# Wide matmuls for the large half of the hidden tokens in the endings of a three-stage transformer kernel

## The edit

In an ending the hi part of the hidden form meets both parts of the weights (hi and lo, 256 columns each) in one matmul of 512 columns that fills the whole bank; the lo part meets the hi weights in one matmul of 256 columns, added to the bank's second half. VectorE then adds both halves of the bank to the result, one after the other. Only the last tile of the last product of the last ending keeps three matmuls of 256 columns. The bank of the first product is passed on after VectorE's addition of its second half (`s_efirst`), which follows ScalarE's copy of its first half. GpSimd takes the sums for one hidden form (t4, form 6) and the four sums of token blocks for the last phase, which VectorE did.

```diff
-    ELOW_AT = [[], [], [], [0, 1, 2], [3, 4], [5, 6, 7], [8, 9, 10]]
+    ELOW_AT = [[], [], [], [], [4], [5, 6, 7], [8, 9, 10]]
...
 # GpSimd
+                if f == 6:
+                    pool.wait_ge(s_elo, EPART * (NF * e + 3) + j + 1)
+                    pool.tensor_tensor(b11, b21, b11, ALU.subtract).then_inc(s_et6, 1)
...
+            def token_sums(b):
+                p = PHASES[b][1]
+                b11, b12, b21, b22 = forms(p, 0, 0), forms(p, 0, 1), forms(p, 1, 0), forms(p, 1, 1)
+                t1, t2, t3, t4 = [xt[XHOME[b]][:, f, :, :] for f in range(4)]
...
+                pool.wait_ge(s_end, ET * 3)
+                pool.tensor_tensor(t1, b12, b11, ALU.subtract).then_inc(s_xt, 1)
+                pool.tensor_tensor(t3, b22, b12, ALU.subtract).then_inc(s_xt, 1)
+                pool.wait_ge(s_xt, 4 * b + 1)
+                pool.tensor_tensor(t2, b22, t1, ALU.subtract).then_inc(s_xt, 1)
+                pool.wait_ge(s_xt, 4 * b + 3)
+                pool.tensor_tensor(t4, b21, t2, ALU.subtract).then_inc(s_xt, 1)
             for e in range(2):
-                for f in (3, 5):
+                for f in (3, 5, 6):
                     for j in range(EPART):
                         ending_hidden_sums(e, f, j)
+                if e == 0:
+                    token_sums(ENDINGS[1])
...
 # VectorE, ending_sum
-                dve.tensor_tensor(out_tile, bank, part, ALU.add).then_inc(s_ec, 1)
+                if ending_tail(e, at_product, t):
+                    dve.wait_ge(s_etail, 1)
+                    dve.tensor_tensor(out_tile, bank[0], part, ALU.add).then_inc(s_ec, 1)
+                    return
+                dve.tensor_tensor(out_tile, bank[0], part, ALU.add).then_inc(s_ehalf, 1)
+                dve.wait_ge(s_ehalf, esum(e, what, t))
+                dve.tensor_tensor(out_tile, bank[1], out_tile, ALU.add).then_inc(s_ec, 1)
+
+            def ending_first(e, t):
+                c21 = ending_out(PHASES[ENDINGS[e]][1], 1, t)
+                dve.wait_ge(s_esnap, ET * e + t + 1)
+                dve.tensor_tensor(c21, ending_ps(0, t, 1), c21, ALU.add).then_inc(s_efirst, 1)
...
             def dve_ending(e):
                 ending_low(e, 1)
+                ending_first(e, 0)
+                ending_first(e, 1)
                 ending_low(e, 2, (0,))
+                ending_first(e, 2)
                 ending_sum(e, "c11", 0)
...
-                    if i == 2:
-                        for j in range(EPART):
-                            ending_hidden_sums(e, 6, j)
...
 # TensorE, ending
                         elif i == 0 and t == 2:
-                            pe.wait_ge(s_esnap, snaps + 1)
+                            pe.wait_ge(s_efirst, snaps + 1)
                         elif i == 1 and t < 2:
-                            pe.wait_ge(s_esnap, snaps + 2 + t)
+                            pe.wait_ge(s_efirst, snaps + 2 + t)
...
-                            w_hi, w_lo = [ew[e][EHOME[i]][:, c // 2, a, c % 2, :] for a in range(2)]
-                            pe.matmul(out_ps, h_hi, w_hi, start=first and c == 0, stop=False, skip_group_check=True)
-                            pe.matmul(out_ps, h_hi, w_lo, start=False, stop=False, skip_group_check=True)
-                            ins = pe.matmul(out_ps, h_lo, w_hi, start=False, stop=c == 2 * EPART - 1, skip_group_check=True)
+                            w_both = ew[e][EHOME[i]][:, c // 2, :, c % 2, :]
...
+                                pe.matmul(ending_bank(i, t), h_hi, w_both, start=first and c == 0, stop=False,
+                                          skip_group_check=True)
+                                ins = pe.matmul(small, h_lo, w_both[:, 0, :], start=False, stop=c == 2 * EPART - 1,
+                                                skip_group_check=True)
```

More of the change, by code:

```diff
@@ L477, in ffn_kernel, with ending_ps, ending_bank, ending_tail @@
         prT_ps = flat[:, 0:RC * P].rearrange("p (c t) -> p c t", c=RC)
-        def ending_ps(i, t):
+        def ending_ps(i, t, small):
             bank = EPRODUCTS[i][0]
-            return ps[:, BP + (ET * i + t) % 2 if bank == 0 else ((BX, BY, BZ), (BP + 2, BP + 3, BR))[bank - 1][t], 0:FF]
+            at_bank = BP + (ET * i + t) % 2 if bank == 0 else ((BX, BY, BZ), (BP + 2, BP + 3, BR))[bank - 1][t]
+            return ps[:, at_bank, small * FF:(small + 1) * FF]
+        def ending_bank(i, t):
+            bank = EPRODUCTS[i][0]
+            at_bank = BP + (ET * i + t) % 2 if bank == 0 else ((BX, BY, BZ), (BP + 2, BP + 3, BR))[bank - 1][t]
+            return ps[:, at_bank, :].rearrange("p (a n) -> p a n", a=2)
+        def ending_tail(e, i, t):
+            return (e, i, t) == (1, NF - 1, ET - 1)
         o_ps = ps[:, 6:8, 0:HB * E].rearrange("p b (h e) -> p b h e", e=E)
@@ L524, in ffn_kernel @@
         s_end, s_esnap, s_ec = sem("ending_made"), sem("ending_copied"), sem("ending_summed")
+        s_efirst, s_ehalf, s_etail = sem("ending_first_added"), sem("ending_large_summed"), sem("ending_tail_small_added")
+        s_et6 = sem("ending_hidden_t4_made")
         s_down, s_rot, s_perm, s_out = sem("down_made"), sem("down_added"), sem("down_copied"), sem("out_stored")
@@ L675, in load_ending @@
                     sp.wait_ge(s_elo, EPART * (NF * e + 5))
+                    sp.wait_ge(s_et6, EPART * (e + 1))
                 else:
@@ L960, in ending_hidden_sums @@
                 b11, b12, b21, b22 = [ending_block(i, j) for i in range(4)]
-                if f == 3:
+                if f == 6:
+                    pool.wait_ge(s_elo, EPART * (NF * e + 3) + j + 1)
+                    pool.tensor_tensor(b11, b21, b11, ALU.subtract).then_inc(s_et6, 1)
+                elif f == 3:
                     pool.wait_ge(s_elo, EPART * NF * e + j + 1)
@@ L1081, in _ @@
                 ending_weight_sums(made_at["c", j])
+            def token_sums(b):
+                p = PHASES[b][1]
+                b11, b12, b21, b22 = forms(p, 0, 0), forms(p, 0, 1), forms(p, 1, 0), forms(p, 1, 1)
+                t1, t2, t3, t4 = [xt[XHOME[b]][:, f, :, :] for f in range(4)]
+                pool.wait_ge(s_wc, 10 * (WHOLES.index(SOURCE[b]) + 1))
+                pool.wait_ge(s_wout, 2 * (WHOLES.index(SOURCE[b]) + 1))
+                pool.wait_ge(s_end, ET * 3)
[5 more added lines that the diff above has]
+                pool.tensor_tensor(t4, b21, t2, ALU.subtract).then_inc(s_xt, 1)
             for e in range(2):
-                for f in (3, 5):
+                for f in (3, 5, 6):
                     for j in range(EPART):
                         ending_hidden_sums(e, f, j)
+                if e == 0:
+                    token_sums(ENDINGS[1])
         @block.scalar
@@ L1291, in ending_high @@
                     elif f in (4, 6):
-                        act.wait_ge(s_et2, (2 * e + (4, 6).index(f)) * EPART + j + 1)
+                        act.wait_ge((s_et2, s_et6)[(4, 6).index(f)], EPART * e + j + 1)
                     act.activation(efh[e][i % 2][:, 2 * j:2 * j + 2, :], ending_part(f, j), ACT.Copy).then_inc(s_ehi, 1)
@@ L1299, in ending_copy @@
                 act.wait_ge(s_xlo, NF * (ph + 1))
-                act.activation(ending_out(PHASES[ph][1], 1, t), ending_ps(0, t), ACT.Copy).then_inc(s_esnap, 1)
+                act.activation(ending_out(PHASES[ph][1], 1, t), ending_ps(0, t, 0), ACT.Copy).then_inc(s_esnap, 1)
             def act_ending(e):
@@ L1541, in token_part @@
                         dve.wait_ge(s_xT, NT)
-                    if b == 5:
-                        dve.wait_ge(s_end, ET * 3)
-                    elif b == 3:
+                    if b == 3:
                         dve.wait_ge(s_wh, 2 * NF)
@@ L1560, in token_part @@
                     dve.wait_ge(s_xhi, form_count(b, f))
+                    if b == ENDINGS[1] and f in (3, 4):
+                        dve.wait_ge(s_xt, 4 * b + f)
                     dve.tensor_tensor(xl[XHOME[b]][:, f, :, :], (b11, b21, b22, t1, t2, t3, t4)[f],
@@ L1684, in ending_low, with ending_hidden_sum @@
                                       efh[e][i % 2][:, 2 * j:2 * j + 2, :], ALU.subtract).then_inc(s_elo, 1)
-            def ending_hidden_sums(e, f, j):
-                dve.wait_ge(s_elo, EPART * (NF * e + (2 if f == 4 else 3)) + j + 1)
+            def ending_hidden_sum(e, j):
+                dve.wait_ge(s_elo, EPART * (NF * e + 2) + j + 1)
                 dve.wait_ge(s_silu, 4 * (downs.index((ENDINGS[e], 0)) + 2 * EPART))
-                dve.tensor_tensor(ending_part(f, j), ending_part(2 if f == 4 else 1, j), ending_part(f, j), ALU.subtract)\
-                   .then_inc(s_et2, 1)
+                dve.tensor_tensor(ending_part(4, j), ending_part(2, j), ending_part(4, j), ALU.subtract).then_inc(s_et2, 1)
             def ending_sum(e, what, t):
@@ L1696, in ending_sum @@
                 c11, c12, c21, c22 = [ending_out(p, i, k * ET + t) for i in range(2) for k in range(2)]
-                x, y, z = [ending_ps(i, t) for i in (1, 3, 2)]
```

(37 more changed lines are left out.)

## What the kernel has to compute

```python
# q, k, v: (4, 8, 576, 64); keys and values are averaged over groups of 8 rows
scores = scale * q @ k_p.T; attn = softmax(scores); x = attn @ v_p
x = x as (2304, 512)                                      # tokens x model
xn = x / rms(x) * rms_g
x = (silu(xn @ w_gate) * (xn @ w_val)) @ w_out            # hidden width 1536
out = silu(x @ w_in) @ w2_out                             # hidden width 2048
```

## The kernel as it stood

| | |
|---|---|
| median of 3 runs | 858.05 us (857.81 to 858.82) |
| span of the profiled execution | 855.9 us |
| TensorE busy | 847.4 us (99%) |
| VectorE busy | 553.8 us (65%) |
| ScalarE busy | 360.1 us (42%) |
| GpSimd busy | 421.6 us (49%) |
| chain that ended last | PE 98%, DMA 1% |
| matmuls of the endings | 1008, in three groups of 336 |

### Its profile

One profiled execution on the slowest core, in us unless ns is written; L12 is line 12 of the kernel. 1 busy time (PEld: TensorE's weight loads), 2 busy tenths in 40 slices (PEclk: granted clock), 3 DMA queues, 4 the chain that ended last, 5 costly groups with the idle time before them and its releaser, 6 DMA issues.

```text
span 855.9 us, 14078 instructions
## 1 busy us (share of the span) xinstructions
PE 847.4 (99%) x5292; PEld 831.0 (97%) x5292; DVE 553.8 (65%) x835; ACT 360.1 (42%) x640; POOL 421.6 (49%) x415
## 2 busy tenths in 40 slices
PE   7999999999999999999999999999999999999998
PEld 7999999999999999999899899999999999999998
DVE  6789757876546579965654345569634798335873
ACT  4689745543221325555553222225333534134521
POOL 6898999883428480577673044280261700004300
PEclk9999999999999999999999999999999999999999
DMA  9971578778969987565779489997689748687762
GB/s 266 280 203 40 222 265 320 269 309 303 353 215 406 412 330 273 188 265 221 280 299 370 156 301 366 373 402 254 258 310 352 247 188 289 249 333 248 256 238 108
DMA packets 95203, 235.79 MB, mean 275 GB/s; under 512 B 23072, under 2 KB 69920, under 8 KB 83616
## 3 DMA queue, kind: packets, MB, share of 16 engines
q1 hardware_dynamic: 95136, 234.90, 75.7%
HBM read 164.10 MB, written 70.78 MB: 274 GB/s over the span
## 4 chain that ended last, share of the span: by engine, by line
PE 98%; DMA 1%; DVE 0%; ACT 0%; SPq 0%; issue 0%
PE ps L2028 17%; PE ps L2027 17%; PE ps L2026 17%; PE ps L2164 5%; PE ps L2163 5%; PE ps L2162 5%; PE ps L1948 4%; PE ps L2124 3%; PE ps L2123 3%; PE ps L2122 3%; PE ps L2093 3%; PE ps L2094 3%; PE ps L2092 3%; PE ps L1917 2%; PE ps L2068 2%; PE ps L2067 2%
## 5 line engine op out<-in xcount | busy, mean ns | idle before, releaser
L2026 PE MATMUL ps<-xh,wr 128*128 128x384 f32 x840 | 281.2, 335 | 0.0
L2028 PE MATMUL ps<-xh,wr 128*128 128x384 f32 x840 | 280.8, 334 | 0.0
L2027 PE MATMUL ps<-xl,wr 128*128 128x384 f32 x840 | 280.7, 334 | 0.0
L2027 PEld LDWEIGHTS ps<-xl,wr 128*128 128x128 f32 x840 | 157.7, 188 | 0.3
L2026 PEld LDWEIGHTS ps<-xh,wr 128*128 128x128 f32 x840 | 157.7, 188 | 0.3
L2028 PEld LDWEIGHTS ps<-xh,wr 128*128 128x128 f32 x840 | 157.6, 188 | 0.0
L2163 PE MATMUL ps<-ew,efh 128*128 128x256 f32 x336 | 95.1, 283 | 0.0
L2164 PE MATMUL ps<-ew,efl 128*128 128x256 f32 x336 | 95.1, 283 | 0.0
L2162 PE MATMUL ps<-ew,efh 128*128 128x256 f32 x336 | 95.1, 283 | 0.0
L1606 DVE TENSOR_TENSOR qt<-ps,qt 128x384 f32<-128x384 f32 x84 | 46.3, 556 | 49.4 <-PE ps L2028 49.4
L964 POOL TENSOR_TENSOR eh<-eh 128x768 f32<-128x768 f32 x8 | 17.2, 2170 | 122.8 <-DVE efl L1683 122.8
(11 more groups left out here) (198 smaller groups left out, 1770.3 us busy)
## 6 DMA issues: line engine op xcount, KB each, us to landing
wr<-ring_home SPq DMA_DIRECT2D x40, 1792.0 KB, 9.8
ring_home<-wr SPq DMA_DIRECT2D x20, 1792.0 KB, 8.0
ew<-ending_home SPq DMA_DIRECT2D x8, 2048.0 KB, 8.8
out_home<-wo SPq DMA_DIRECT2D x14, 1024.0 KB, 9.4
fw<-fold_home SPq DMA_DIRECT2D x8, 1536.0 KB, 7.5
ew<-out_home SPq DMA_DIRECT2D x24, 512.0 KB, 6.9
fw<-out_home SPq DMA_DIRECT2D x18, 512.0 KB, 6.5
ending_home<-eb SPq DMA_DIRECT2D x16, 512.0 KB, 10.7
```

What stands on the lines that cost most here:

```text
L2026: pe.matmul(out_ps, w_hi, x_hi, start=first and c == 0, stop=False, skip_group_check=True)
L2027: pe.matmul(out_ps, w_hi, x_lo, start=False, stop=False, skip_group_check=True)
L2028: ins = pe.matmul(out_ps, w_lo, x_hi, start=False, stop=c == 1, skip_group_check=True)
```

## On the chip

The kernel now needs 1.9% more time.

| | before | after |
|---|---|---|
| median of 5 runs | 858.82 us | 875.43 us |
| ratio, 95% interval | | 1.0193 [1.0182, 1.0205] |
| span of the profiled execution | 855.9 us | 873.0 us |
| mean granted TensorE clock in it | 1.000 | 0.988 |

The change makes the kernel 16.6 us slower. Its matmuls are quicker, as the timeline of TensorE after the change shows for a stretch of the first ending without waits (start, duration, engine, line, operation); it answers to the earlier trace rows.

The account below looks back on a forecast made before the run. The prediction took TensorE, busy for 99% of the span, to set the time: 858.05 - 4.4 (quicker matmuls) + 7.8 (first bank's waits) + 3.0 (moved sums) = 864.5 us, range 859.5 to 869.5, slower at 0.85.

Parts of the forecast that it names:

- the wait for the first bank: First product's bank, both endings: its release queues behind four VectorE subtractions taking 8.40 us; TensorE idles 3.9 us each, +7.8 us.
- the moved sums: First ending only: GpSimd's token and form sums stretch the fifth product's four lower parts, delaying its bank; 3 us more.
- the sum of 864.5: Whole kernel: 858.05 - 4.4 + 7.8 + 3.0 = 864.5 us, with no term for a lower TensorE clock.
- the gain of the wide matmul: Endings, 41 of 42 product tiles: chunks of 0.347 against 0.36 us, 328 x 13.3 ns = 4.4 us gained.

## Afterwards

### Why the prediction was right on the side and wrong on the size

**The main cause.** The change costs 16.6 us (875.43 against 858.82 us) because TensorE stands idle three times for about 4 us in the endings, and its granted clock falls to half in each of these waits. Twice it waits 3.7 us, once in each ending, for VectorE to free the first product's bank; once, in the first ending, it waits 4.1 us for the bank of the fifth product. Behind each wait the clock is at 0.50 (1.2 of 2.4 GHz) for 5 to 5.6 us, and a chunk (the matmuls for 128 hidden rows of one token tile) takes 0.64 instead of 0.35 us: 7.7 us more in all. With the additions that free the first product's bank moved ahead of the last subtractions in VectorE's queue the kernel took 863.8 us; with the sums that the change gave to GpSimd back on VectorE instead, 866.8 us; with both edits, 856.6 us, at a clock of 1.000 and with 0.7 us of waits in the endings. The two savings, 11.6 and 8.6 us, make 20.2, close to the 18.9 us that both save together.

**Right: the wait for the first bank.** The prediction said that the bank's release stands in VectorE's queue behind four subtractions which GpSimd stretches to 8.40 us, and that TensorE idles 3.9 us for it in both endings. The trace shows 8.38 us and a wait of 3.7 us in each. A copy put in the same place of the kernel before, with none of the wide matmuls, makes waits of 3.53 us and costs 10.5 us (868.8 us).

**Right, but too small: the moved sums.** The change also moved sums of a hidden form and of token blocks from VectorE to GpSimd. The prediction gave 3 us to a wait of TensorE behind them, in the first ending only; it was 4.1 us. Eight subtractions of VectorE took 16.93 us beside GpSimd; with the sums back on VectorE they take 7.1 us (two groups of 3.56), and the wait is gone. The token sums make the difference that the prediction named: in the second ending, beside the form's sums alone, the eight took 13.62 us and the wait was 0.4 us. The Trainium skill, "SBUF — State Buffer", section "Who interferes with whom", says that a VectorE instruction with two SBUF inputs contends with a GpSimd instruction that reads SBUF, and one with at most one SBUF input, outside the two-port modes, does not. The trace agrees: the subtractions with two SBUF inputs go from 0.89 to 2.1 us each, while VectorE's additions that read one input from PSUM take 0.41 to 0.42 us whether GpSimd runs beside them (at 716.87 us) or not.

**Wrong: the sum took TensorE to resume at full pace.** It counted the idle time, 7.8 + 3.0 us, and put nothing for what follows it, without a reason. The 26 chunks at half clock behind the three waits cost 7.7 us more. This is the step that failed: with it the sum of 864.5 would have been 872.2 us, and it alone is enough to leave the range, which ended at 869.5. The other 3.2 us up to 875.4 are about 0.8 us of gain that did not come, 1.3 us of the later wait and 1.2 us of two short waits in the second ending. The Trainium skill, "TensorE: Matmul & The Clock Gate", section "What's actually happening", says that the clock is gated by how busy the engine has been and has the levels 1.2 and 2.4 GHz. The traces agree: in the endings the granted clock is 1.00 or 0.50, and it fell only within or just behind a wait. The prediction should have put a price for this beside every wait.

**Too large: the gain of the wide matmul.** The prediction gave it 4.4 us, from 0.347 us a chunk against 0.36 before. In the first ending all chunks at full clock ran at that pace, but 108 of the second took 0.353, so the change's gain was about 3.6 us. With the bank released earlier and the sums back on VectorE, where the loss is gone, the kernel is 1.8 us faster than before (0.9979 [0.9969, 0.9988]); there 220 chunks took 0.353, which leaves 2.8 us of gain, and short waits take a part of it.

**What remains.** Counted from one start of a matmul to the next, the loss adds up in the trace: the two endings together take 138.3 us instead of 120.9, 17.4 more. The three long waits are 12.1 of it (3.9, 4.3 and 3.9, each some 0.2 us more than the idle time that the profile gives), two short ones in the second ending 1.2, the low clock 7.7, and the quicker matmuls give back 3.6. The two profiled spans differ by 17.1, as the first ending began 0.3 us earlier. How long the clock is low is not the same in every execution, though: of the five timed after the change one had a mean granted clock of 0.996, where the others had 0.988 to 0.992, and took 873.28 us, only 2.2 us below the median. There is no trace of that one, so it stays open why it lost nearly as much.

### What to carry to other kernels

When a release moves from one engine's queue to another's, look at what stands ahead of it in the new queue, at how long that work takes with its neighbours running; moving two additions ahead of the last subtractions was worth 11.6 us here. Work moved to GpSimd to relieve VectorE can slow VectorE by more than it takes over: here a subtraction with both inputs in SBUF took 2.1 instead of 0.89 us. A wait of 3 to 4 us on a saturated TensorE should be priced with a possible stretch at half clock behind it: here that cost between nothing and 2.7 us for a wait of 3.5 to 4.1.

### What the runs showed of the hardware that was not expected

- Two waits of the same 3.53 us, in the two endings of one execution, had different ends: after one the granted clock stayed at 1.00, after the other it was 0.51 for 5.6 us. So the idle time alone did not decide it. When the clock fell differed as well: 1 to 2 us before the end of the wait in all three after the change (2.4 to 2.7 us lost to the low clock behind each), but 0.7 to 0.9 us after it in both waits with the sums back on VectorE (1.7 us lost each). What decides it is open.
- Wide and narrow matmuls in turn run at one of two paces at full clock, 0.347 or 0.353 us a pair. In these traces the pace stayed the same while TensorE ran on without a gap, and changed only where it was held up, if only by some hundredths of a us: with the bank released earlier and the sums back on VectorE it was 0.347 in the first two tiles of an ending, 0.353 after a wait of under 0.4 us, and in the first ending 0.347 again after a delay of 0.14 us at 708.5. Its cause was not tried.
- Beside each other VectorE lost far more than GpSimd. A subtraction of 128x768 on VectorE went from 0.89 us to 2.1; a GpSimd sum of that shape took 1.84 us without such a subtraction beside it (at 299.11 us in the kernel before) and 2.2 to 2.5 with it. Whether the two take turns is not shown: that would be 2.7 us for a pair, and the pairs took 2.1 to 2.5.
